# Recurrent gated cell ahead of attention and an MLP on one core: the first stage reordered, with tanh gates and a mask on GpSimd

## The edit

All of it lies in the cell's stage and the step out of it.

- Output gates are tanh of half the input; DVE adds 1 and the denominator is doubled. Exp and tanh are the only tables used there. The gate inputs are requested on SP among the tile loads, and no longer on ACT.
- Forget and input gates come in one request in place of six.
- The gate chain runs in parts of 128 tokens, a half of one in each of the first eight tiles' steps on DVE.
- From tile 2 on the causal mask is no longer two matmuls of `expo`; POOL zeroes the upper triangle of `dec` after the exponential.
- On PE `back`, `xT`, `expo` and `egrow` now stand between a tile's scores and the cell of the tile before; on DVE the normalisation of tile t-2 and `xT_lo` of t-3 stand before `numerators` of t.
- Weight pieces start at tile 7; the first projections after the cell are reordered, and one is put behind the first two attention units. Fewer warm-up matmuls are issued.

```diff
-WARM_UP = 30
-KEEP_UP = 3
+WARM_UP = 24
+KEEP_UP = 2
...
-        tail = {NT - 1: v0[0:1], NT: v0[1:3] + [k0], NT + 1: [v0[3], k1, q0], NT + 2: [q1] + v0[4:]}
+        tail = {NT - 1: v0[0:2], NT: [v0[2], k0], NT + 1: [v0[3], q0, k1], NT + 2: [q1, v0[4]]}
+        late_v = v0[5:]
...
         for t in range(NT + 3):
             if t < NT:
                 order.append(("scores", t))
-            if B < t + 1 < NT:
+            if 2 <= t <= NT + 1:
+                order.append(("back", t - 2))
+            if t >= 3:
+                order.append(("xT", t - 3))
+            if t + 1 < NT:
+                order.append(("expo", t + 1))
+            if B <= t + 1 < NT:
                 order.append(("egrow", t + 1))
             if 1 <= t <= NT:
                 order.append(("cell", t - 1))
                 if t - 1 < NS:
                     order.append(("state", t - 1))
-            if t + 1 < NT:
-                order.append(("expo", t + 1))
-            if t + 1 == B:
-                order.append(("egrow", t + 1))
-            if 2 <= t <= NT + 1:
-                order.append(("back", t - 2))
-            if t >= 3:
-                order.append(("xT", t - 3))
             order += tail.get(t, [])
...
+        order += [("att", 0), ("att", 1)] + late_v
...
+        TANH_AT = {0: 0, 1: 1, 3: 2, 5: 3, 7: 4, 9: 5}
+        OG_LOAD_AT = {1: (0, 1), 3: (2, 3), 6: (4, 5)}
...
-        SIG_AT = 2
-        GATE_PARTS = [(0, P), (P, 2 * P), (2 * P, 4 * P), (4 * P, S)]
-        CHAIN_A = {0: 2, 3: 3}
-        CHAIN_B = {1: 2, 4: 3}
-        FIRST_CUT = {1: 2, 4: 3}
-        SECOND_CUT = {2: 2, 5: 3}
-        first_at = {3 + 2 * j: j for j in range(N_FIRST)}
+        CHAIN_A = {2 * c - 4: c for c in range(2, CHUNKS)}
+        CHAIN_B = {2 * c - 3: c for c in range(2, CHUNKS)}
+        CUT_AT = {2 * c - 2: c for c in range(2, CHUNKS)}
+        first_at = {7: 0, 9: 1, 10: 2, 11: 3}
...
-            for k_ in range(3):
-                sp.dma_start(fgs[BH * k_:BH * (k_ + 1), :], fg).then_inc(gates_in, 16)
-                sp.dma_start(brel[BH * k_:BH * (k_ + 1), :], ig).then_inc(gates_in, 16)
+            sp.dma_start(gates[:, :, :], fig.unsqueeze(0).to_broadcast([3, BH, 2, S])).then_inc(gates_in, 16)
...
+                for j in OG_LOAD_AT.get(t, ()):
+                    part = slice(OG_ORDER[j] * NT // OP, (OG_ORDER[j] + 1) * NT // OP)
+                    sp.dma_start(sig[:, part, :], og[:, part, :]).then_inc(og_in[j], 16)
...
+            def mask(t):
+
+                after_read(pool, ("expo", t))
+                nc.gpsimd.affine_select(out=dec[t % 2][:, :, :], in_=dec[t % 2][:, :, :], compare_op=ALU.is_ge, fill=0.0,
+                                        base=0, pattern=[[0, H], [1, P]], channel_multiplier=-1).then_inc(masked, 1)
+
...
-            for r in range(2, RA):
-                nc.gpsimd.memset(kq[r][:, :, :, :], 0.0).then_inc(kq_zero[r], 1)
+            nc.gpsimd.memset(kq[3][:, :, :, :], 0.0).then_inc(kq_zero[3], 1)
             gate_left(1)
             gate_parts(1)
             for t in range(NT):
+                if t - 1 in CUT_AT:
+                    gate_left(CUT_AT[t - 1])
+                    gate_parts(CUT_AT[t - 1])
+                if t >= B:
+                    mask(t)
...
-                if t in SECOND_CUT:
-                    gate_left(SECOND_CUT[t])
...
-                if t in SECOND_CUT:
-                    gate_parts(SECOND_CUT[t])
                 if t in first_at:
-                    pool.wait_ge(decayed, t - B + 1)
+                    pool.wait_ge(qg_ok, t - B + 1)
+                    pool.wait_ge(decayed, min(t + 1, NS) - B)
                     piece_lo(first_at[t])
...
-            def sigmoids(parts):
-                for r in parts:
-                    part = slice(r * NT // OP, (r + 1) * NT // OP)
-                    act.wait_ge(og_in[r], 16)
-                    nc.scalar.activation(sig[:, part, :], sig[:, part, :], ACT.Sigmoid).then_inc(sig_ok, 1)
+            def gate_tanh(j):
+
+                part = slice(OG_ORDER[j] * NT // OP, (OG_ORDER[j] + 1) * NT // OP)
+                act.wait_ge(og_in[j], 16)
+                nc.scalar.activation(sig[:, part, :], sig[:, part, :], ACT.Tanh, scale=0.5).then_inc(sig_ok, 1)
...
-            nc.scalar.activation(warm[:, 0:1], warm[:, 1:2], ACT.Sigmoid)
-            for r in OG_ORDER[:OG_EARLY]:
-                og_load(r)
-            nc.scalar.activation(kq[1][:, :, :, :].rearrange("p w a t -> p (w a t)"),
-                                 warm[:, 1:2].to_broadcast([P, 2 * PAIRS * P]), ACT.Copy).then_inc(kq_zero[1], 1)
+            nc.scalar.activation(warm[:, 0:1], warm[:, 1:2], ACT.Exp)
...
-                if b:
-                    sigmoids(OG_ORDER[:OG_EARLY])
-                    nc.scalar.activation(warm[:, 2:3], warm[:, 1:2], ACT.Exp)
...
+            cut(1, True)
             for t in range(NT + 3):
-                if B < t + 1 < NT:
+                if t in CUT_AT:
+                    cut(CUT_AT[t], False)
+                if t in first_at:
+                    piece_hi(first_at[t])
+                if t >= 3:
+                    xT_hi(t - 3)
+                if t in CUT_AT:
+                    cut(CUT_AT[t], True)
+                if t + 1 < NT:
+                    decay(t + 1)
+                if 2 <= t <= NT + 1:
+                    x_twice(t - 2)
+                if B <= t + 1 < NT:
                     query_decay(t + 1)
-                if t >= 3:
-                    x_twice(t - 3)
                 if 1 <= t <= NT:
                     y_evac(t - 1)
-                if t + 1 < NT:
-                    decay(t + 1)
-                if t + 1 == B:
-                    query_decay(t + 1)
-                if t == 0:
-                    cut(1, True)
-                if t in SECOND_CUT:
-                    cut(SECOND_CUT[t], True)
-                if t in FIRST_CUT:
-                    cut(FIRST_CUT[t], False)
-                if t == SIG_AT:
-                    sigmoids(OG_ORDER[OG_EARLY:])
-                if t >= 3:
-                    xT_hi(t - 3)
-                if t in first_at:
-                    piece_hi(first_at[t])
+                if t in TANH_AT:
+                    gate_tanh(TANH_AT[t])
...
+            dve.wait_ge(gates_in, 16)
...
-                after_read(dve, ("expo", t))
+                if t >= B:
+                    dve.wait_ge(masked, t - B + 1)
+                else:
+                    after_read(dve, ("expo", t))
...
-                chained(nc.vector.tensor_scalar(dn[:, 1, :], nat[:, :, HD], -1.0, 1.0, ALU.mult, ALU.max))
+                chained(nc.vector.tensor_scalar(dn[:, 1, :], nat[:, :, HD], -2.0, 2.0, ALU.mult, ALU.max))
                 link()
-                chained(nc.vector.tensor_tensor(dn[:, 2, :], dn[:, 1, :], nat[:, :, HD], ALU.max))
+                chained(nc.vector.scalar_tensor_tensor(dn[:, 2, :], nat[:, :, HD], 2.0, dn[:, 1, :], ALU.mult, ALU.max))
...
-                nc.vector.tensor_tensor(xn[t % 2][:, 0:D], xm[:, :], sig[:, n, :], ALU.mult).then_inc(xn_ok, 1)
+                nc.vector.scalar_tensor_tensor(xn[t % 2][:, 0:D], sig[:, n, :], 1.0, xm[:, :], ALU.add, ALU.mult)\
+                    .then_inc(xn_ok, 1)
...
 
             for t in range(NT + 3):
-                if t < NT:
+                if t < 2:
                     numerators(t)
-                    if t < NS:
-                        weigh_values(t)
-                if 1 <= t <= NS:
-                    state_step(t - 1)
+                    weigh_values(t)
+                if 2 <= t <= NS + 1:
+                    state_step(t - 2)
                 if t in CHAIN_A:
                     gate_chain_a(CHAIN_A[t])
                 if t in CHAIN_B:
                     gate_chain_b(CHAIN_B[t])
-                if t > NT:
-                    xT_lo(t - 3)
                 if 2 <= t <= NT + 1:
                     normalise(t - 2)
-                if 3 <= t <= NT:
+                if t >= 3:
                     xT_lo(t - 3)
+                if 2 <= t < NT:
+                    numerators(t)
+                if 2 <= t < NS:
+                    weigh_values(t)
                 for key in tail.get(t, []):
                     if key[0] == "qkproj":
                         qk_lo(key)
...
                                      start=True, stop=False, skip_group_check=True)
-                    nc.tensor.matmul(ps[:, bank], causal_b[:, :], ident_b[:, :].unsqueeze(1).to_broadcast([P, PAIRS, P]),
-                                     start=False, stop=False, skip_group_check=True)
+                    if t < B:
+                        nc.tensor.matmul(ps[:, bank], causal_b[:, :], ident_b[:, :].unsqueeze(1).to_broadcast([P, PAIRS, P]),
+                                         start=False, stop=False, skip_group_check=True)
                     for a in range(PAIRS):
                         h = PAIRS * j + a
                         at = (b * H + 2 * a + j) * P
...
```

(84 more changed lines are left out.)

## The computation

```python
for t in range(S):
    m_new = np.maximum(f_gate[:, :, t] + m, i_gate[:, :, t])
    f_stab = np.exp(f_gate[:, :, t] + m - m_new)
    i_stab = np.exp(i_gate[:, :, t] - m_new)
    m = m_new
    C = f_stab[:, :, None, None] * C + i_stab[:, :, None, None] * np.einsum('bhd,bhe->bhde', vt, kt)
    n = f_stab[:, :, None] * n + i_stab[:, :, None] * kt
    h_tilde = np.einsum('bhde,bhe->bhd', C, qt)
    nq = np.einsum('bhd,bhd->bh', n, qt)[:, :, None]
    denom = np.maximum(np.abs(nq), 1.0)
    o = 1.0 / (1.0 + np.exp(-o_gate[:, :, t]))
    y[:, :, t] = o * h_tilde / denom
```

## Baseline

| | us |
|---|---|
| median of 3 runs (range) | 386.95 (386.19 to 388.68) |
| the profiled execution's time, its span | 387.18, 385.3 |
| PE busy in the span | 355.7 (92%) |
| DVE busy | 207.4 (54%) |
| ACT busy | 168.4 (44%) |
| POOL busy | 68.1 (18%) |

### One profiled run, no edit

The page is one execution under the profiler, slowest core; times in us unless marked ns, Lnnn a source line. Parts: engine busy times, 40 slices in busy tenths (PEclk is TensorE's granted clock), DMA queues, the critical chain, the costliest instruction groups (busy, mean ns, idle before and its releaser), DMA issues. The chain is left out here.

```text
span 385.3 us, 7526 instructions
## 1 busy us (share of the span) xinstructions
PE 355.7 (92%) x2920; PEld 308.3 (80%) x2920; DVE 207.4 (54%) x439; ACT 168.4 (44%) x377; POOL 68.1 (18%) x79
## 2 busy tenths in 40 slices
PE   8979699998788999999977988999999999999996
PEld 3668577787676988988855878979899899899896
DVE  4976968765479778687887543641121321132122
ACT  7377364544467677476666433431111111111110
POOL 4353545430001111000543340000000000000000
PEclk9998799999999999999998999999999999999999
DMA  7962335300604133030342110000000100010001
GB/s 220 269 203 70 110 111 141 106 2 1 165 0 125 43 75 91 2 74 10 84 111 73 43 62 0 2 1 3 0 2 0 68 2 0 2 68 2 0 0 70
DMA packets 12067, 23.19 MB, mean 60 GB/s; under 512 B 1504, under 2 KB 8416, under 8 KB 12032
## 3 DMA queue, kind: packets, MB, share of 16 engines
q1 hardware_dynamic: 10832, 19.22, 17.7%
q10 hardware_dynamic: 864, 1.97, 1.7%
q0 software_dynamic: 336, 1.51, 1.4%
HBM read 17.59 MB, written 1.97 MB: 51 GB/s over the span
## 5 line engine op out<-in xcount | busy, mean ns | idle before, releaser
L1572 PE MATMUL psS<-w_ch_hi,rT_lo 128*128 128x320 f32 x144 | 44.5, 309 | 0.0
L1572 PE MATMUL psS<-w_ch_lo,rT_hi 128*128 128x320 f32 x144 | 44.4, 309 | 0.0
L1572 PE MATMUL psS<-w_ch_hi,rT_hi 128*128 128x320 f32 x144 | 44.3, 308 | 0.0
L1271 DVE SCALAR_TENSOR_TENSOR rT_lo<-psB,rT_hi 128x512 fp32r<-128x512 f32 x18 | 12.5, 692 | 49.1 <-ACT rT_hi L908 49.1
L1271 DVE SCALAR_TENSOR_TENSOR rT_lo<-psBcell,rT_hi 128x512 fp32r<-128x512 f32 x18 | 12.5, 692 | 47.3 <-ACT rT_hi L908 47.3
L822 ACT ACTIVATE pr<-psS,negmax 128x768 f32<-128x768 f32 (+5 forms) x48 | 30.1, 638 | 12.7 <-issue 8.7
L908 ACT ACTIVATE rT_hi<-psBcell 128x512 fp32r<-128x512 f32 x18 | 10.8, 599 | 52.1 <-PE psBcell L1282 52.1
L908 ACT ACTIVATE rT_hi<-psB 128x512 fp32r<-128x512 f32 x18 | 10.8, 599 | 50.6 <-PE psB L1282 50.6
L1282 PE MATMUL psS<-ks,qs 128*128 128x512 f32 (+3 forms) x128 | 30.1, 361 | 0.0
L1141 DVE TENSOR_REDUCE negmax<-psS 128x1 f32<-128x768 f32 (+5 forms) x48 | 27.5, 616 | 4.2 <-PE psS L1467 4.2
L1572 PEld LDWEIGHTS psS<-w_ch_hi,rT_hi 128*128 128x128 f32 x144 | 27.0, 188 | 1.3
(11 more groups left out here) (305 smaller groups left out, 910.9 us busy)
## 6 DMA issues: line engine op xcount, KB each, us to landing
kq<-in_k_q SPq DMA_DIRECT2D x24, 160.0 KB
ks<-ks SPq DMA_DIRECT2D x8, 384.0 KB, 4.3
vone<-in_v SPq DMA_DIRECT2D x12, 164.0 KB
sig<-in_og ACTq DMA_DIRECT2D x6, 320.0 KB, 7.4
knat<-in_kn SPq DMA_DIRECT2D x12, 160.0 KB
raw<-in_w_ch SPq DMA_DIRECT2D x6, 320.0 KB, 2.9
out_x<-fin SPq DMA_DIRECT2D x12, 160.0 KB, 1.9
raw<-in_w_tok SPq DMA_DIRECT2D x4, 384.0 KB, 4.1
```

Of the source, the lines that this page charges most:

```text
L1271: nc.vector.scalar_tensor_tensor(rT[t % RR][1][:, :], ps[:, :], 0.0, as_f32(rT[t % RR][0][:, :]), ALU.max, ALU.subtract).then_inc(free(key ...
L1572: last = nc.tensor.matmul(ps[:, 512 * (a % 2):512 * (a % 2) + D], lw, rw, start=(m == 0 and j == 0), stop=(m == CM - 1 and j == 2))
```

## Measured

Change in run time: +2.2%.

The changed kernel took 396.01 us (median of 4 runs, 393.96 to 397.12) against 386.71 us. The ratio is 1.0225, with an interval of 1.0168 to 1.0281: 2% slower, where 2% faster was forecast. The profiled execution took 396.5 us, its span is 394.7 us.

What follows compares the result with a forecast made beforehand. The prediction took PE to bound the cell's steady tiles, with PE running dry around 43 us in the slower early ones. Its terms, 1.5 + 4.5 + 0.5 + 0.5 = 7 us, gave 380 us, range 375 to 385.5.

Steps and rivals of the forecast that it cites:

- The gates: Cell start: one request, without competing output gate loads and with one table, brings the first tile forward by about 1.5 us.
- Even gate parts: Early tiles: the gate chain in even parts removes most of PE's dry stretch around 43 us; 4.5 of 5.9 us taken.
- The ring through DVE: Tile loop: next tile's scores wait for a DVE chain of 5.3 us plus 0.3, the old period of 5.6 us.
- The sum's small figure for the mask: Tile loop: mask matmuls occupied PE about 4 us over ten tiles; little of it will be seen, 0.5 us in all.
- The new way out: Step from the cell to attention: the reordered projections may bring half a microsecond.
- The way to no gain: Early tiles: gate steps, DVE chain and POOL's work reach 6.7 us each, PE gaps, clock falls repeatedly; ends at 388 us.

## Afterwards

### Why the prediction was wrong

**The gates were said to come 1.5 us earlier in one request; they came 4.5 us later, and that is the cause of the slowdown.** The step counted requests, six against one, and did not ask on how many DMA engines the one would run. Its outermost dimension is the three copies. With only that request in flight the DMA share was 0.16 to 0.21 between 3 and 7 us, that of three of 16 engines, at 55 to 68 GB/s, and mostly three of its 48 packets were under way at once. In the changed kernel the first scan began at 11.23 us in place of 6.70. PE ran out of warm-up matmuls at 8 us and idled until 15.3, and the granted clock fell meanwhile: 1.00 up to 11 us, 0.50 from 12 to 13, 0.70 from 15 to 20. Its first matmuls took 0.63 us for one that took 0.38 before. With the same bytes laid out as 48 outermost rows, and nothing else changed, the rate was 240 GB/s, the scan began at 4.46 us, attention 7.3 us earlier, and the kernel took 387.95 us, ratio 0.998 (0.995 to 1.001) where the changed kernel's is 1.0225 (1.0168 to 1.0281). Put alone into the kernel before, the broadcast request made it 4.4 us slower (ratio 1.0113, 1.0082 to 1.0143). The forecast of 1.5 us itself came out once the request ran on many engines: with the rows, the first exponential came at 10.70 us against 12.29.

The Trainium skill's page "DMA: Bandwidth & Descriptors", section "Rules for kernel authors", says that a leading zero-stride broadcast of c copies confines the whole DMA to at most c engines. With three copies that is 0.19 of the engines, and the shares of 0.16 to 0.21 agree.

**Even gate parts were said to win 4.5 us of the dry stretch,** the 3.4 us around 43 us in which PE stood idle while DVE worked a long gate part, and the half clock behind it. There they did: tiles 2 to 7 took 33.2 us against 39.5, 6.3 us less, with a granted clock of 1.00 from 20 to 60 us. What the sum left out is that time was lost elsewhere. The way from the first tile's numerators (DVE's product of scores and decays) to the third's took 2.5 us more; three half parts and a normalisation now stand ahead of the third on DVE. Tiles 7 to 11 took 2.2 us more, with more of the weights' splitting in them; part of that is the mask on GpSimd, as with the mask back on PE they took 22.2 us, against 23.5 in the same kernel with it on GpSimd. The way from the last numerators to attention added 1.4 us. So a term of 4.5 us became 1.65 over the tiles and 0.2 up to attention. That is why the kernel with its gates mended, in which attention began only 1.8 us earlier than before (102.72 against 104.51), ends level, at 0.998, and not 2% faster.

**The ring through DVE was said to need 5.6 us a tile and to hide the saved mask matmuls.** (The ring is scores, turning back, normalising, the low half of `xT`, and the next numerators.) It was over-priced: with the gate chain moved ahead of the tiles it ran at 5.2 to 5.3 us with PE full, 0.3 us under the old 5.6, so the saved matmuls do show where nothing else holds a tile up. What held the early tiles at 6.25 us was the half part of the chain that DVE works in each of them. It took about 2.3 us there, and DVE had 1.26 us free in each tile without it, which leaves the 1 us that was lost. Ahead of the loop such half parts took only 1.0 and 1.3 us; in the loop their operations stood still beside GpSimd's, as the last section shows. By these figures they would about have fitted without that, an estimate that no run tried. With the mask back on PE the early tiles still took 6.2 to 6.3 us, so the select, GpSimd's masking operation, was not the brake there. The sum's small figure for the mask, 0.5 us, came out as no gain, for another reason than the one given.

**The new way out was said to bring 0.5 us.** It lost: PE waited 4.8 us for the copy of the keys and restarted at a lower clock (0.65 from 110 to 115 us; 1.62 against 0.93 us for the first four matmuls). The old order filled the wait; the kernel was 1.0 us faster, which is inside the intervals (0.9964 against 0.9979), so this loss is seen in the trace and not settled by the times.

**The way to no gain was said to be gaps in every early tile with a clock that falls repeatedly, 388 us.** Gaps there were, 1 us in 5, but the clock stayed at 1.00 from 20 to 60 us. It fell once in the loop, to 0.73 from 60 to 65 us, after PE had idled 2.4 us. Most of the time was lost before the first tile.

**What stays open.** From the first attention matmul to the end the profiled executions took 280.8 us before and 284.7 after, for the same work but for one projection that now lies in it, and between 281.6 and 285.7 in the six kernels that were tried. Of the 3.9 us after, about 1 us is lost at attention's start, where the clock is low, 1.6 us the stalled operation shown below, and 1.9 us a second fall of the clock: 0.50 from 216 to 222 us, with 1.00 at the same work before (208 to 216 us). Some 0.6 us came back later. Why such losses fall where they do was not followed. They need no change of the program: the kernel before alone ranged from 385.73 to 390.19 us on one chip.

### What to carry to other kernels

Before several requests are merged into one, look at the outermost dimension of what the one would move: it, more than the number of requests, set here how many DMA engines worked (240 against 55 to 68 GB/s for the same bytes), and the DMA share in a short window while it is alone in flight shows it. The first load that everything waits for deserves its own line in a prediction, with its landing time, since nearly all of a delay can reach the end: in the kernel before, a first scan 5.1 us later made it 4.4 us slower. Work that is spread evenly over the steps of a loop is free only if its engine has room in each step; here DVE had 1.26 us a tile, and the work took 2.3 beside GpSimd, though only 1.0 to 1.3 without it.

### What the runs showed of the hardware

Operations of DVE whose inputs both lie in SBUF stood still here while a GpSimd operation that had begun first was at work. Before, this one began 0.02 us ahead of the GpSimd operation:

```profile
191.06 0.42 DVE L1041 TENSOR_TENSOR x_lo<-yf,x_hi 128x256 fp32r<-128x256 f32 x1
191.08 2.08 POOL L605 TENSOR_TENSOR w_ch_hi<-raw,w_ch_hi 64x768 fp32r<-64x768 f32 x1 [1.30 <-ACT w_ch_hi L681]
```

In the changed kernel it began 0.11 us behind it:

```profile
197.54 1.81 POOL L604 TENSOR_TENSOR w_ch_hi<-raw,w_ch_hi 64x768 fp32r<-64x768 f32 x1 [1.18 <-ACT w_ch_hi L688]
197.65 1.99 DVE L1044 TENSOR_TENSOR x_lo<-yf,x_hi 128x256 fp32r<-128x256 f32 x1
```

The same operation takes 0.42 or 1.99 us, by who began first, and a shift of a tenth of a microsecond moved all that follows by 1.6 us. The Trainium skill's page "SBUF — State Buffer", section "Who interferes with whom", states that a DVE instruction with two SBUF inputs contends with a GpSimd instruction that reads SBUF, and that issue order decides which of the two is blocked. The two pairs of lines agree.

The cell's stage pays for this too. In the changed kernel's loop the scan of a half part took 1.24 us behind GpSimd's work on `qg`, where it took 0.47 ahead of the loop:

```profile
49.86 1.51 POOL L663 TENSOR_TENSOR qg<-kq,eg 128x512 f32<-128x512 f32 x1 [0.69 <-PE psBcell L1339]
50.41 1.24 DVE L936 TENSOR_TENSOR_SCAN m_run<-gates,m_run 48x128 f32<-48x128 f32 x1
```

No run moved GpSimd's work to see what that would give.

The select of 128x1024 took 1.25 us, half of the 2.4 us that eight times the 0.29 us of a 128x128 one gives.
